# The expert stage's six token buffers moved to addresses that are multiples of 64 bytes

**Trace summary.** One profiled execution on the slowest core, in us unless ns is written; L12 is line 12 of the kernel. 1 busy time (PEld: TensorE's weight loads), 2 busy tenths in 40 slices (PEclk: granted clock), 3 DMA queues, 4 the chain that ended last, 5 costly groups with the idle time before them and its releaser, 6 DMA issues.

```text
span 1405.0 us, 23689 instructions
## 1 busy us (share of the span) xinstructions
PE 1370.0 (98%) x6885; PEld 1106.1 (79%) x6886; DVE 620.4 (44%) x1313; ACT 539.2 (38%) x860; POOL 206.7 (15%) x322
## 2 busy tenths in 40 slices
PE   7999999999999999999999998799999999999997
PEld 5777787787777877877878887678888878888886
DVE  4544545544544554554453356753222273223521
ACT  3554534435435345345344353132221263223521
POOL 2110000000000000000000001423323263233432
PEclk9999999999999999999999999799999999999999
DMA  5230001001001000000000000542111163212301
GB/s 171 103 91 17 31 17 46 15 1 46 15 1 46 16 15 31 16 15 31 15 0 30 1 31 16 195 158 105 39 43 45 37 253 118 101 45 92 103 33 39
DMA packets 66835, 78.11 MB, mean 56 GB/s; under 512 B 44624, under 2 KB 44656, under 8 KB 66672
## 3 DMA queue, kind: packets, MB, share of 16 engines
q1 hardware_dynamic: 51744, 40.39, 9.2%
q0 software_dynamic: 9984, 28.34, 6.0%
q10 hardware_dynamic: 5072, 8.93, 1.8%
HBM read 59.81 MB, written 18.89 MB: 56 GB/s over the span
## 4 chain that ended last, share of the span: by engine, by line
PE 93%; DVE 3%; ACT 1%; issue 1%; DMA 1%; SPq 0%; POOL 0%; ACTq 0%; DVEq 0%; POOLq 0%
PE PS L599 27%; PE PS L583 26%; PE PS L696 15%; PE PS L722 15%; PE PS L707 2%; PE PS L520 1%; PE PS L678 1%; PE PS L538 1%; PE PS L561 1%; PE PS L544 1%; DVE sel_b L1271 1%; PE PS L568 1%; PE PS L549 0%; PE PS L553 0%; DMA relu_g<-in_x_dram 0%
## 5 line engine op out<-in xcount | busy, mean ns | idle before, releaser
L1076 DVE TENSOR_TENSOR g_lo<-relu_g,g_hi 128x512 fp32r<-128x512 f32 (+1 forms) x144 | 95.4, 663 | 394.7 <-ACT g_hi L831 394.6
L818 ACT ACTIVATE relu_g<-PS 128x512 f32<-128x512 f32 (+1 forms) x144 | 82.7, 574 | 411.7 <-PE PS L583 398.0
L599 PE MATMUL PS<-wout_hi,g_hi 128*128 128x512 f32 x544 | 224.3, 412 | 2.0 <-DVE g_lo L1076 1.9
L583 PE MATMUL PS<-xt_hi,win_hi 128*128 128x512 f32 (+1 forms) x576 | 218.6, 380 | 0.0
L583 PE MATMUL PS<-xt_hi,win_lo 128*128 128x512 f32 (+1 forms) x576 | 218.3, 379 | 0.0
L583 PE MATMUL PS<-xt_lo,win_hi 128*128 128x512 f32 (+1 forms) x576 | 217.9, 378 | 0.0
L599 PE MATMUL PS<-wout_hi,g_lo 128*128 128x512 f32 x544 | 213.0, 392 | 0.0
L599 PE MATMUL PS<-wout_lo,g_hi 128*128 128x512 f32 x544 | 212.1, 390 | 0.0
L1084 DVE CUSTOM_DVE_ANT_0 junk<-y_sb,emb 128x512 bf16<-128x512 f32 x256 | 176.0, 688 | 6.3 <-DVE logit_blk L1084 2.0
L599 PEld LDWEIGHTS PS<-wout_hi,g_hi 128*128 128x128 f32 x544 | 102.2, 188 | 42.5 <-issue 22.0
L696 PE MATMUL PS<-we_hi,xg_hi 128*128 (+1 forms) x312 | 126.8, 407 | 1.8 <-DVE xg_lo L1320 1.4
(11 more groups left out here) (219 smaller groups left out, 1802.8 us busy)
## 6 DMA issues: line engine op xcount, KB each, us to landing
we_raw<-in_moe_w_dram SPq DMA_DIRECT2D x28, 1024.0 KB, 5.4
moe_rows<-y_sb ACTq DMA_DIRECT2D x32, 256.0 KB, 2.2
x_tok<-in_x_dram SPq DMA_DIRECT2D x60, 128.0 KB, 2.5
y_sb<-in_moe_w_in_dram POOLq DMA_DIRECT2D x8, 512.0 KB, 3.8
y_sb<-in_moe_w_out_dram POOLq DMA_DIRECT2D x8, 512.0 KB, 3.8
emb<-in_moe_expert_emb_dram SPq DMA_DIRECT2D x1, 2048.0 KB, 7.9
x_g<-moe_rows,gather_idx POOLq DMA_INDIRECT x42, 3.6
gate_g<-gates,gather_idx POOLq DMA_INDIRECT x40, 2.4
```

The costliest lines, as they stand in the source:

```text
L583: last = nc.tensor.matmul(PS[:, f % 2, 0:n], w[:, c, f * P:(f + 1) * P], v[:, c, 0:n], start=(m == 0), stop=(m == 3 * CD - 1))
L599: last = nc.tensor.matmul(PS[:, YB + t, :], v[:, f % 2, t * P:(t + 1) * P], w[:, f, :], start=(f == 0 and m == 0), stop=(f == CF1 - 1 and ...
L818: nc.scalar.activation(relu_t[:, 0:n], PS[:, f % 2, 0:n], ACT.Relu).then_inc(relu_done, 1)
L1076: nc.vector.tensor_tensor(g_lo[:, f % 2, 0:n], g_full[:, 0:n], g_hi[:, f % 2, 0:n].bitcast(F32), ALU.subtract).then_inc(glo_done, 1)
```

**Starting point.**

- time, median of 3 runs: 1406.32 us (1405.86 to 1406.59)
- the profiled execution's own time: 1406.78 us
- its span: 1405.0 us
- mean granted clock of TensorE: 0.986
- TensorE matmul busy: 1370.0 us (98%)
- TensorE weight load busy: 1106.1 us (79%)
- VectorE busy: 620.4 us (44%)
- ScalarE busy: 539.2 us (38%)
- GpSimd busy: 206.7 us (15%)
- matmuls of the first expert layer, L696: 3 forms x 312
- matmuls of the second expert layer, L722: 3 forms x 304

**Computes.**

```python
def reference(**kw):
    # attention between 512 tokens and 32 states per head; both results side by side
    a = softmax(x @ state.T / 8);   xread = a @ state
    a2 = softmax(state @ x.T / 8);  sread = a2 @ x
    x = concat([xread, sread]) -> (4352 tokens, 512)
    # dense block
    x = relu(x @ w_in) ** 2 @ w_out              # 512 -> 2048 -> 512
    # expert block: each token to the one of 8 experts that fits best
    logits = normalised(x) @ normalised(expert_emb).T / tau
    e = argmax(logits);  gate = softmax(logits)[e]
    return gate * (relu(x @ w1[e]) @ w2[e])      # 512 -> 1024 -> 512
```

**Patch.** Six declarations are moved up, to directly behind `y_g`. The allocator places tensors in the order in which they are declared, so the six buffers now lie ahead of the small tensors of the routing, and those lie 24,576 bytes higher. No instruction is added, removed or reordered.

```diff
         we_raw = sb("we_raw", [P, NQ, WQ])
         y_g = sb("y_g", [P, 2, DM])
+        x_g = sb("x_g", [P, 2, DM])
+        xg_hi = sb("xg_hi", [P, 2, CD, P], F32R)
+        xg_lo = sb("xg_lo", [P, 2, CD, P], F32R)
+        h_sb = sb("h_sb", [P, FF2])
+        ht_hi = sb("ht_hi", [P, CF2, P], F32R)
+        ht_lo = sb("ht_lo", [P, CF2, P], F32R)
         ones = sb("ones", [P, P])
         rb = sb("rb", [P, NT * NE])
...
         scatter_idx = [sb(f"scatter_idx{i}", [P, 1], I32) for i in range(2)]
-        x_g = sb("x_g", [P, 2, DM])
-        xg_hi = sb("xg_hi", [P, 2, CD, P], F32R)
-        xg_lo = sb("xg_lo", [P, 2, CD, P], F32R)
-        h_sb = sb("h_sb", [P, FF2])
-        ht_hi = sb("ht_hi", [P, CF2, P], F32R)
-        ht_lo = sb("ht_lo", [P, CF2, P], F32R)
         second.close()
```

**Forecast.** The prediction took TensorE's expert matmuls, one behind the other, to bound the kernel. 39 groups at L696 and 38 at L722 give 77 x 0.16 = 12.3 us, so 1406.3 - 12.3 = 1394.0; forecast 1394 us, range 1392 to 1407.

**After the run.** Change in run time: -0.61%.

The kernel takes 1397.55 us (median of four runs, 1396.64 to 1398.8) against 1406.14 us before (median of four, 1405.86 to 1406.59). The ratio is 0.9939 with a 95% interval from 0.9922 to 0.9956, so the change makes the kernel faster by 0.6%, or 8.6 us. The profiled execution took 1398.8 us with a span of 1397.1.

The account below looks back on a forecast made before the run.

Parts of the forecast that it names:

- What bounds the stage, and the direction: Expert stage: the chain of waits is TensorE's matmuls one behind the other; only a change to its own step moves the end.
- The transposes, expected to give nothing: Transposes from the moved buffers: 4 take 0.44 us from a misaligned buffer and 0.44 from an aligned one, so no gain.
- If alignment is the difference: Expert matmuls: stationary operands starting at multiples of 64, not 32 bytes past, give back 0.16 us per group of 24.
- The rival that was true: Expert matmuls: the step comes from how moving and stationary addresses lie to each other; time stays at 1406, chance 0.35.
- The weight loads as an argument against: Weight loads take 188 ns in the expert stage and 189 ns in the dense stage, which speaks against an alignment effect.
- Registers in the addresses, ruled out: First expert group: it has constant addresses and took 5.86 us, restart included, so registers do not explain the long step.
- The size: Expert groups at L696 and L722: 77 x 0.16 = 12.3 us gained, from 5.60 to 5.44 us per group.
- A side sum: Expert step grown like L599's: 2.77 us for 12 matmuls, below the present 2.80, so about 1404; slower had chance 0.05.

**Why the prediction was right about the time and wrong about the cause.**

The main cause, as the runs show it: the change brought the expert stage's stationary operands to a distance from its moving weights (the start of one less the start of the other) that is a multiple of 512 bytes. Before, it was 160 bytes more than one. With that the step from one matmul to the next falls from 233 ns to 227 ns in the later half of each group, 24 matmuls take 5.49 or 5.50 us in place of 5.60, and over 77 groups this makes the 8 us. What each start is a multiple of does not matter. The time lay in the forecast range and moved the way that was forecast, but for a reason that the prediction had given as one against a gain: as to the cause this was luck.

- **What bounds the stage, and the direction: right.** The prediction held that TensorE's own step sets the end of the expert stage, so that only that step can move the time, and took from the dense stage that a shorter step was to be had. The kernel went from 1406.14 to 1397.55 us, and the chain of waits shows the gain in the two lines of expert matmuls, 5.60 us before and 5.49 or 5.50 after for each group of 24.
- **The transposes, expected to give nothing: right.** Four from `x_g` took 0.44 us before and after, eight from `h_sb` 0.87.
- **The cause: wrong.** The step that failed is "If alignment is the difference": the prediction compared buffers that began 32 bytes past a multiple of 64 with dense buffers that began at one, and took the start itself for the reason. With weights and tokens both moved 32 bytes off such multiples, the kernel took 1397.64 us; with only the weights moved, and each token buffer at a multiple of 64, it took 1406.33; with the token buffers at their old place, but 352 bytes further, so that the distance is a multiple of 512, it took 1397.48. The two kinds of buffer differed in a second thing that was not looked at: the distance between the operands. In the dense stage that is a multiple of 512 in both layers (`win_hi` to `xt_hi` 161,216 - 21,952 = 272 x 512; `wout_hi` to `g_hi` 177,600 - 87,488 = 176 x 512), in the expert stage before the change it was not.
- **The rival that was true: named, but priced wrongly.** The prediction did name how moving and stationary addresses lie to each other, as the way in which the time would stay at 1406. It is what the runs show, and the change happened to put that distance right too: what lies between the start of the weights and the token buffers is now only buffers that are multiples of 512 bytes long. That the token buffers begin at a multiple of 64 as well comes from the weights, which begin at one (21,952). Working out that distance before and after (160 and 0) would have turned the argument against the gain into one for it.
- **The weight loads as an argument against: of no weight.** A load lasted 188 ns before and after. The recorded length of a load does not show this cost; only the step does.
- **Registers in the addresses, ruled out: right.** The prediction held that the long step does not come from addresses that TensorE takes from registers. The first expert group has constant addresses and fell by the same 0.10 us, from 5.86 to 5.76.
- **The size: 12.3 us were forecast, 8.6 measured.** The forecast was 77 groups of 24 that each fall from 5.60 to 5.44 us. The mis-sized term is the group after the change, put at 2 x 2.72 = 5.44 us and measured at 5.49 or 5.50. The yardstick was the dense block's first layer (L583), which runs straight behind another long group and has the short step from its first matmul on; an expert group stands behind transposes, and its first ten or so steps average 231 ns. The dense block's second layer (L599) shows that in the trace of before: behind transposes its 12 matmuls took 2.74 or 2.77 us. 2.77 for the first half and 2.72 for the second are 5.49, and with it (5.60 - 5.49) x 77 = 8.5 us; with 2.74 it would have been 10.8, so a part of the close fit is choice.
- **A side sum: wrong.** For a slower step the prediction took 2.77 us for 12 matmuls and gave about 1404 us. A group of 24 has two such halves, so that (5.60 - 5.54) x 77 = 4.6 us, and about 1401.7. The forecast does not rest on it.

Between 160 or 32 bytes off (5.59 to 5.60 us a group), 192 off (5.51 or 5.52) and 0 (5.49 or 5.50) the cost is graded. That two reads of the same memory meet, the weight load for the next matmul and the stream of the present one, fits this and was not shown: no record tells which of the two waits. No other distance was tried, so it is not known whether 64, 128 or 256 bytes off are free too.

**What to carry to other kernels.**

Where the step between long matmuls differs by a few ns among stages that do the same, compare the addresses of stationary and moving operand with each other, not each with a round number: a line of padding, or the order of the declarations, was worth 0.6% here. Test it by moving both operands by the same amount and then one of them alone; only a cost that hangs on their distance survives the first and changes with the second. When a step is borrowed from another stage as a yardstick, take it from a group that stands behind the same kind of work.

**What the runs showed of the hardware.**

TensorE's step depends on the distance between the start of its stationary operands and that of its moving ones, here for float32r matmuls of 512 columns at the full granted clock (1.00 of 2.4 GHz from 1060 to 1385 us in the kernels before and after), each with a weight load of its own. The old place of the token buffers is behind the small tensors of the routing, the new one ahead of them:

| what was moved | distance within 512 | 24 matmuls, us | kernel, us |
|---|---|---|---|
| kernel before | 160 | 5.60 | 1406.14 |
| tokens, old place, 32 bytes | 192 | 5.51, 5.52 | 1399.85 |
| tokens, old place, 352 bytes | 0 | 5.49, 5.50 | 1397.48 |
| kernel after | 0 | 5.49, 5.50 | 1397.55 |
| tokens, new place, 32 bytes | 32 | 5.59 | 1405.1 |
| `ht_hi` and `ht_lo` alone, 32 bytes | 0 and 32 | 5.49 and 5.60 | 1400.99 |
| weights and tokens, 32 bytes | 0 | 5.49, 5.50 | 1397.64 |
| weights alone, 32 bytes | 32 | 5.60 | 1406.33 |

Unexpected as well: with the good distance the step is not short at once. Behind transposes it takes about ten matmuls, at 231 ns on average, until it falls to 227 and stays there. At 160 or 32 bytes off it stays near 233 through all 24.

The Trainium skill, on its page "TensorE: Matmul & The Clock Gate" in the section "Step-by-step: what each phase is for", tells of two independent read ports, one for the streamed operand and one for the weight load. Here the measurement decides: steps of 227 and 233 ns for the same matmuls at other distances show that the time depends on how the two operands' addresses lie to each other. Whether the two reads meet in the memory was not shown.
